# The end of the last block: gated rows in two halves of 256 tokens, copies on two engines, stores on two queues

**Profiler page.** One profiled execution on the slowest core, in us unless ns is written; L12 is line 12 of the kernel. 1 busy time (PEld: TensorE's weight loads), 2 busy tenths in 40 slices (PEclk: granted clock), 3 DMA queues, 4 the chain that ended last, 5 costly groups with the idle time before them and its releaser, 6 DMA issues.

```text
span 1236.7 us, 25174 instructions
## 1 busy us (share of the span) xinstructions
PE 1190.2 (96%) x8085; PEld 1039.8 (84%) x8086; DVE 688.0 (56%) x1214; ACT 479.8 (39%) x965; POOL 478.3 (39%) x463
## 2 busy tenths in 40 slices
PE   4999999999999999999999999999999999999997
PEld 4777777787888999999999888888888888888886
DVE  7888988886525444544544445445445454454433
ACT  3666665565324433433333333332322323223211
POOL 8468777753573526174358462220020201100000
PEclk9999999999999999999999999999999999999999
DMA  6233343353477878687778864230030302101000
GB/s 227 72 110 121 125 134 104 104 172 117 173 225 225 233 223 247 200 257 233 237 234 266 240 222 152 58 103 27 26 77 26 103 26 54 49 26 52 26 1 26
DMA packets 109091, 164.78 MB, mean 133 GB/s; under 512 B 48336, under 2 KB 84944, under 8 KB 108496
## 3 DMA queue, kind: packets, MB, share of 16 engines
q1 hardware_dynamic: 97296, 115.68, 30.2%
q0 software_dynamic: 11712, 47.98, 12.4%
HBM read 107.45 MB, written 56.16 MB: 132 GB/s over the span
## 4 chain that ended last, share of the span: by engine, by line
PE 79%; POOL 5%; DMA 5%; issue 4%; DVE 3%; ACT 2%; SPq 1%; another core or an unknown queue 0%; DVEq 0%; ACTq 0%; POOLq 0%
PE pD L1991 14%; PE pD L2102 12%; PE pA L2102 12%; PE pA L2023 8%; PE pS L2023 8%; PE pA L2116 6%; PE pA L1800 5%; PE pX L2116 3%; PE pS L2116 3%; DMA hidP<-hid_rows 2%; DVE W L1285 1%; DMA hid_rows<-hid 1%; POOL qk L715 1%; DMA stage<-w 1%; POOL prods L731 1%
## 5 line engine op out<-in xcount | busy, mean ns | idle before, releaser
L1991 PE MATMUL pD<-we,xsH 128*128 x612 | 189.5, 391 | 0.1
L1800 PE MATMUL pA<-W 64*128 64x128 f32 (+3 forms) x1920 | 137.8, 284 | 17.1 <-DVE W L1285 11.6
L1733 DVE TENSOR_TENSOR gs<-pD,sig 128x512 f32<-128x512 f32 x72 | 49.8, 692 | 173.5 <-ACT sig L1216 145.1
L1800 PEld LDWEIGHTS pA<-W 64*128 64x128 f32 (+3 forms) x1920 | 113.5, 171 | 36.5 <-issue 17.7
L935 POOL DMA_INDIRECT pair<-y_sorted,y_row x40 | 39.2, 980 | 248.8 <-DMA z_rows<-pair 229.9
L1991 PEld LDWEIGHTS pD<-we,xsH 128*128 128x128 f32 x612 | 114.1, 188 | 22.3 <-issue 0.4
L1991 PE MATMUL pD<-we,xsL 128*128 x306 | 120.0, 392 | 0.0
L1216 ACT ACTIVATE sig<-pD 128x512 f32<-128x512 f32 x72 | 43.2, 600 | 196.6 <-PE pA L2102 193.0
L1285 DVE TENSOR_TENSOR W<-W,prods 128x512 f32<-128x512 f32 (+1 forms) x120 | 102.6, 861 | 21.3 <-PE pA L1800 16.9
L2023 PE MATMUL pA<-we,hidH 128*128 (+1 forms) x448 | 114.4, 336 | 0.0
L1465 DVE STREAM_TRANSPOSE pA<-hidP 128x512 f32<-128x512 f32 x98 | 64.6, 705 | 83.8 <-DMA hidP<-hid_rows 83.6
(11 more groups left out here) (288 smaller groups left out, 2731.1 us busy)
## 6 DMA issues: line engine op xcount, KB each, us to landing
hid_rows<-hid SPq DMA_DIRECT2D x49, 512.0 KB, 3.3
hidP<-hid_rows SPq DMA_DIRECT2D x196, 128.0 KB, 2.9
stage<-w POOLq DMA_DIRECT2D x48, 384.0 KB
qk<-qk_t SPq DMA_DIRECT2D x24, 512.0 KB, 3.7
y_sorted<-yo SPq DMA_DIRECT2D x53, 192.0 KB
xs<-x_sorted SPq DMA_DIRECT2D x200, 48.0 KB, 2.3
fT<-f_t SPq DMA_DIRECT2D x12, 512.0 KB, 5.0
vN<-v_n SPq DMA_DIRECT2D x24, 256.0 KB, 2.9
```

What stands on the lines that cost most here:

```text
L1733: dve.tensor_tensor(gs[:], pD[:, f % 2 * 512:f % 2 * 512 + TT], sig[f % 2][:], ALU.mult).then_inc(s_u, 1)
L1800: ins = pe.matmul(pA[par][keys, s, c * P:(c + 1) * P], both[r, 1, c, keys], both[r, 0, c], start=True, stop=True)
L1991: ins = pe.matmul(hidden_bank(t, h), (xsL if a else xsH)[t.par][:, k * P:(k + 1) * P], we[:, bass.ds(at + (b * WE + k * F + h * HF), HF)], ...
```

**Old kernel.**

| what | us |
|---|---|
| measured, median of 3 (lowest to highest) | 1229.58 (1229.27 to 1231.06) |
| profiled execution, its own time | 1238.38 |
| profiled execution, span of the trace | 1236.7 |
| TensorE busy in the span | 1190.2 (96%) |
| VectorE busy | 688.0 (56%) |
| ScalarE busy | 479.8 (39%) |
| granted TensorE clock, mean | 0.997 |

**Reference program.**

```python
# 1: gated linear attention, a recurrence over 768 steps -> x (3072 x 384)
# 2: mixture of 8 experts, two per token, softmax weights  -> x (3072 x 384)
# 3: gated block, d_model 384, d_ff 1536
def _moe2_ref(x, w_gate, w_val, w_out, rms_g):
    rms = np.sqrt(np.mean(x * x, axis=-1, keepdims=True) + 1e-06)
    xn = x / rms * rms_g
    g = xn @ w_gate
    silu = g * (1.0 / (1.0 + np.exp(-g)))
    val = xn @ w_val
    return (silu * val @ w_out).astype(np.float32)
```

**Modification.** In the last step (f = 11) of the last tile, ScalarE still makes one sigmoid of 512 columns; the products gs and u, uH and uL are made in two halves of 256 columns. VectorE's order is gs, u of half 0, gs, u of half 1, uL of half 0, uL of half 1. TensorE's last product takes accumulators 0 and 1 first, then 2 and 3; within a pair it goes by part (high-high, high-low, low-high), and only the low-high matmuls wait for uL. Accumulators 0 and 2 are copied by VectorE and 1 and 3 by ScalarE, each as soon as its own last matmul is done. Each is stored by a DMA of its own of 192 KB, the first three issued by SyncE and the fourth by ScalarE. All other steps and tiles are as before.

```diff
--- before.py
+++ after.py
@@ -427,6 +427,10 @@
         s_ul = sem("s_ul")
         s_o = sem("s_o")
         s_fin = sem("s_fin")
+        s_end = sem("s_end")
+        s_fin_end = sem("s_fin_end")
+        s_out_end = sem("s_out_end")
+        s_out_last = sem("s_out_last")
 
         block = ctx.enter_context(nc.Block())
 
@@ -534,6 +538,7 @@
         TAB_COUNT, TAB = 1, 16
         ZS, MS = 2 * TS + 2, TS + 1
         FIRST = 2
+        LAST = (F2C - 1) % 2
         RV, RQ, RA, PL = 7, 3, 4, 5
 
         @block.sync
@@ -684,9 +689,17 @@
                 if (t + 1).before(NT2):
                     regroup(t + 1)
             wide_tiles(sp, wide)
-            store_tile(Tile(NT2 - 1, None, 2))
-            for s in s_out:
-                sp.wait_ge(s, 16 * (NT2 // 2))
+            t = NT2 - 1
+            for j in range(TS - 1):
+                if j % 2:
+                    wait_alone(sp, s_fin_end, j // 2 + 1)
+                else:
+                    wait_alone(sp, s_fin, t * TS + j // 2 + 1)
+                sp.dma_start(out[t][:, j * DM:(j + 1) * DM], fin[t % 2][:, j]).then_inc(s_out_end, 16)
+            for n, s in enumerate(s_out):
+                sp.wait_ge(s, 16 * (NT2 // 2 - (n == t % 2)))
+            sp.wait_ge(s_out_end, 16 * (TS - 1))
+            sp.wait_ge(s_out_last, 16)
 
         @block.gpsimd
         def _(pool):
@@ -1238,9 +1251,26 @@
                         root(t + 1)
                     if NEXT_Z <= f < NEXT_Z + KC and (t + 1).before(NT2):
                         high_z(t + 1, f - NEXT_Z)
+                    if f == F2C - 1 and t.i is None and t.c == NT2 - 1:
+                        return
                     sigmoid(t, f)
                     high_u(t, f)
             wide_tiles(act, wide)
+            act.wait_ge(s_gv, NT2 * F2C)
+            act.wait_ge(s_u, 2 * (NT2 * F2C - 2))
+            act.activation(sig[LAST][:], pD[:, LAST * 512:LAST * 512 + TT], ACT.Sigmoid).then_inc(s_sig, 1)
+            act.wait_ge(s_o, NT2 * F2C - 2)
+            for h in range(2):
+                c = slice(h * TT // 2, (h + 1) * TT // 2)
+                act.wait_ge(s_u, 2 * (NT2 * F2C - 1) + 2 * h + 2)
+                act.copy(uH[LAST][:, c], u[LAST][:, c]).then_inc(s_uh, 1)
+            t = Tile(NT2 - 1, None, 2)
+            for j in (1, 3):
+                act.wait_ge(s_end, j + 1)
+                act.wait_ge(s_out[t.par], t.over(2, 16))
+                act.copy(fin[t.par][:, j], out_bank(j)).then_inc(s_fin_end, 1)
+            act.wait_ge(s_fin_end, 2)
+            act.dma_start(out[NT2 - 1][:, 3 * DM:4 * DM], fin[t.par][:, 3]).then_inc(s_out_last, 16)
 
         @block.vector
         def _(dve):
@@ -1766,11 +1796,31 @@
                     if NEXT_Z <= f < NEXT_Z + KC and more:
                         turn_z(t + 1, f - NEXT_Z)
                         low_z(t + 1, f - NEXT_Z)
+                    if f == F2C - 1 and t.i is None and t.c == NT2 - 1:
+                        return
                     product(t, f)
                     if f == 0 and t.c >= 1:
                         take_out(t - 1)
             wide_tiles(dve, wide)
-            take_out(Tile(NT2 - 1, None, 2))
+            done = NT2 * F2C - 1
+            dve.wait_ge(s_ul, done)
+            for h in range(2):
+                c = slice(h * TT // 2, (h + 1) * TT // 2)
+                dve.wait_ge(s_sig, done + 1)
+                dve.tensor_tensor(gs[:, c], pD[:, LAST * 512:LAST * 512 + TT][:, c], sig[LAST][:, c],
+                                  ALU.mult).then_inc(s_u, 1)
+                dve.wait_ge(s_u, 2 * done + 2 * h + 1)
+                dve.tensor_tensor(u[LAST][:, c], pA[0][:, LAST, 0:TT][:, c], gs[:, c], ALU.mult).then_inc(s_u, 1)
+            for h in range(2):
+                c = slice(h * TT // 2, (h + 1) * TT // 2)
+                dve.wait_ge(s_uh, done + h + 1)
+                dve.tensor_tensor(uL[LAST][:, c], u[LAST][:, c], uH[LAST][:, c].bitcast(F32),
+                                  ALU.subtract).then_inc(s_ul, 1)
+            t = Tile(NT2 - 1, None, 2)
+            for j in (0, 2):
+                dve.wait_ge(s_end, j + 1)
+                dve.wait_ge(s_out[t.par], t.over(2, 16))
+                dve.tensor_copy(fin[t.par][:, j], out_bank(j)).then_inc(s_fin, 1)
 
         @block.tensor
         def _(pe):
@@ -2104,11 +2154,25 @@
                                         start=n == 0, stop=n == len(order) - 1)
                 ins.then_inc(s_gv, 1)
 
+            def end_product(t, f, high, at):
+                for h, n, (a, b) in [(h, n, ab) for h in range(2) for n, ab in enumerate(PARTS)]:
+                    pe.wait_ge(s_ul if a else s_uh, t.times(F2C, f + 1 + h))
+                    for j in range(2 * h, 2 * h + 2):
+                        ins = pe.matmul(out_bank(j), (uL if a else uH)[f % 2][:, j * P:(j + 1) * P],
+                                        outL[:, f * DM:(f + 1) * DM] if b else high[:, at * DM:(at + 1) * DM],
+                                        start=False, stop=n == 2)
+                        if n == 2:
+                            ins.then_inc(s_end, 1)
+
             def last_product(t, f):
-                pe.wait_ge(s_ul, t.times(F2C, f + 1))
+                if not (t.i is None and t.c == NT2 - 1 and f == F2C - 1):
+                    pe.wait_ge(s_ul, t.times(F2C, f + 1))
                 if t.c == 0 and f % (F2C // THIRDS) == 0:
                     pe.wait_ge(s_last, 2 * THIRDS + f // (F2C // THIRDS) + 1)
                 high, at = (outHa, f) if f < OUT_A else (outHb, f - OUT_A)
+                if t.i is None and t.c == NT2 - 1 and f == F2C - 1:
+                    end_product(t, f, high, at)
+                    return
                 for j in range(TS):
                     if f == 0 and t.c >= 1:
                         pe.wait_ge(s_fin, t.times(TS, j - TS + 1))
```

**Predicted.** The prediction took the last tile's end as an unhidden chain: make u, last product, copies, store. Savings of 1.5 + 1.4 + 0.8, about 3.7 us, gave a forecast of 1225.9 us, range 1224.7 to 1227.6.

**After the run.** Run time stayed within half a per cent, down by 0.35%.

| what | before | after |
|---|---|---|
| measured, median of 10 (lowest to highest), us | 1229.38 (1228.08 to 1235.39) | 1226.30 (1223.24 to 1227.30) |
| ratio after/before, 95% interval | | 0.9965 (0.9953 to 0.9977) |
| profiled execution, its own time, us | 1238.38 | 1223.24 |
| span of its trace, us | 1236.7 | 1221.6 |
| last sigmoid starts at, us | 1225.18 | 1213.78 |

What follows compares the result with a forecast made beforehand.

Steps and rivals of the forecast that it cites:

- The last product starts earlier: Last tile's end, TensorE's wait for uL: with halves the 12 matmuls start 1.4 us earlier, about 1.5 us saved.
- the sum: Savings at the last tile's end added up: 1.5 + 1.4 + 0.8, about 3.7 us.
- The copies: After the last matmul: one copy of some 0.5 us instead of 2.0 us until the last issue, 1.4 us saved.
- The store: Last piece of 192 KB lands in 2.4 us against 3.2 for 768 KB: 0.8 us saved at best, 0.6 certain.
- the sharing: The last 192 KB piece shares the DMA engines with the third, issued just before; 0.6 us saved for certain, 0.8 at best.
- the step behind the term: End of the last tile: after the last copy comes the last store's issue, near 1230.1 us, then its landing.
- The other side: Last store on ScalarE's fresh queue: first DMA might take 6.0 us to land, so no gain at all, 1229.5 us.

**Why the prediction was right, and where a step missed.**

**The main cause.** At the very end of the kernel nothing else hides the work, so the time is one chain from the last sigmoid to the landing of the last store, and the change shortened it from 11.52 to 7.82 us in the traces, by 3.70 us. The measured time fell from 1229.38 to 1226.30 us, ratio 0.9965 (0.9953 to 0.9977). It comes from three moves that were taken apart: the last product starts on the first 256 tokens of u, the copies follow accumulator by accumulator, and the store is cut in four. With the halves alone, four copies behind all matmuls and one store, the tail was 1.28 us shorter than before and the ratio 0.9989 (0.9980 to 0.9998). With the copies and stores cut up but u still made in one piece it was 2.67 us shorter, so the halves add 1.03 to these. With everything as changed but one store of 768 KB in place of four, it was 8.73 us, so the four stores are worth 0.91. The last two kernels have ratios of 0.9967 and 0.9970, which the changed kernel's 0.9965 cannot be told from: what each of these moves adds to the others rests on one trace of each kernel.

**The last product starts earlier.** Predicted: 1.4 us earlier, some 1.5 us at its end. Measured: it starts 2.13 us after the last sigmoid in place of 3.48, so 1.35 us, and it is the same 2.39 us from there to the copy behind its last matmul as before. The mechanism holds. TensorE's wait between step 10's last matmul and this product shrank from 1.43 us to 0.08 (from 1215.83 to 1215.91): the high part of the first half was expected just before TensorE had finished step 10, and it came a little after. The 1.5 in the sum was more than the wait of 1.43 that it was read from.

**The copies.** Predicted: 1.4 us, since the copies run beside the matmuls or beside each other and one is left behind the last matmul. From the last matmul to the last issue it was 0.51 us in place of 1.98, a saving of 1.47. But the second engine, which this counted on, added nothing. With all four copies on VectorE the last store was issued 0.39 us later and the tail was 7.80 us, no longer than with two engines (7.82). What pays is that a copy waits for its own accumulator alone.

**The store.** Predicted: 0.8 us, because the last piece is small and lands in 2.4 us in place of 3.2. That the piece shares the DMA engines with the third was named, and 0.6 us given as the least with it; the sum took 0.8, the sharing at nothing. Measured: 0.88 us from the last issue to the end (2.79 in place of 3.67). The sum came out, but by two errors that cancel, which is luck. The landing was taken from loads and was too long: with the third store left out the fourth landed in 1.9 us and the span ended 2.46 us after its issue, which by itself would save 1.2 us. The sharing costs more than nothing: it took back 0.33 us (2.79 against 2.46). And the step behind the term failed. The prediction let the last copy and the fourth store's issue set the end, and in the changed kernel they do not. Made 0.29 us later, by giving the fourth store to SyncE, or 0.39 us later, by leaving the copies to VectorE, the issue did not move the end (7.84 and 7.80 us). The end is held by the third store: it is issued 4.93 us after the last sigmoid, 0.10 us before the fourth, each needs the DMA engines for about 0.5 us, and the fourth lands only when both are through. In every run with a third and a fourth store the span ended 2.85 to 2.91 us after the third's issue. With the third left out the tail was 7.50 us; with the second left out it stayed at 7.84. That the two come so close follows from the new order of the last product, in which accumulators 2 and 3 are finished one matmul apart; with the old order, one accumulator after another, the issues were 0.45 us apart and the fourth store landed in 1.9 us. The halves with accumulator 2 finished ahead of 3 were not run. Such an order need not gain much, because in the changed kernel the DMA engines are busy without a gap from the first piece to the fourth, from about 1218.5 to 1220.6.

**The other side.** Feared: a first DMA on ScalarE's queue that takes 6.0 us to land, as one of the earliest loads on SyncE's queue did. It took 2.3 us, and 1.9 us when the third piece was not close ahead of it. The queue costs nothing here, and it brings nothing either. The prediction of 1225.9 us is 0.4 us below the measured median, and its 3.7 us lie between the 3.1 by the medians and the 4.3 by the ratio; that they are the tail's 3.70 to a tenth owes something to the luck in the store.

**What is not from the change.** The two traces lie 15.1 us apart, 11.4 of it ahead of the last sigmoid. In seven further traces of kernels that do the same work up to there, the sigmoid started anywhere between 1212.9 and 1219.0 us. Taking the tail off the medians leaves 1216.2 us before and 1216.8 after. Most of the 11.4 us arose in the first 400 us, where the trace after holds 50 more matmuls. Why the one profiled execution of before fell back there stays open.

**What to carry to other kernels.**

At the end of a kernel, measure from the last event that both versions share: here the tail showed a gain of 3.7 us, while that event itself came anywhere within 6 us in kernels with the same work ahead of it. Cut the last product, copy and store into pieces, and let each piece wait for its own input alone; that was the gain, and neither a second copying engine nor a second DMA queue, each taken away by itself, added to it. When the last pieces come closer together than one piece keeps the DMA engines busy (here 0.10 us against 0.5), the last one waits for the data of the one before it, and making it ready sooner is lost. So choose the order of the last product by when the stores can start, and look at whether the DMA engines still have a gap to fill.

**What the runs showed of the hardware that was not expected.**

- Stores of 192 KB landed in 1.9 us when the one ahead had been issued 0.45 us earlier or more, sooner than the 2.4 us of loads of that size in the same kernel; the same store took 2.3 us when another of 192 KB had been issued 0.10 us before it on another engine's queue.
- The first data of a store of 192 KB moved some 0.85 us after its issue, and the span ended about 1.0 us after the last data (issue of the third store at 1219.92, data from 1220.77 to 1221.8, end at 1222.8, with the second store left out).
- From issue to the end of the span, one store of 768 KB took 3.65 to 3.73 us. The Trainium skill, "DMA: Bandwidth & Descriptors", section "Anatomy of one DMA — SWDGE (gpsimd) path", states a fixed 2.0 us and 436 GB/s for a DMA issued by GpSimd. Worked out from that page, as an estimate, 768 KB would take 3.8 us and 192 KB 2.45 us; these stores, issued by SyncE and ScalarE, landed in 3.2 and 1.9 us, so the measured ones are both shorter, by some 0.6 us, and the step between the two sizes agrees.
